# Giving the third step's weight loads to the queue before the last head's inverses and output moves

### Which function is being tuned?

```python
def _attn_ref(q, k, v, centroids):          # q, k, v: (2, 8, 768, 64)
    ...
    mask = q_assign[:, :, :, None] == k_assign[:, :, None, :]
    scores = scale * np.matmul(q, k.transpose(0, 1, 3, 2))
    scores = np.where(mask, scores, -1000000000.0)
    scores = scores - np.max(scores, axis=-1, keepdims=True)
    attn = np.exp(scores)
    attn = attn / (np.sum(attn, axis=-1, keepdims=True) + 1e-09)
    return np.matmul(attn, v).astype(np.float32)

def _moe_ref(x, w_in, w_out):               # x: (1536, 512), w_in: (512, 2048)
    h = x @ w_in
    g = np.maximum(h, 0.0) + np.log1p(np.exp(-np.abs(h)))
    return (g @ w_out).astype(np.float32)

def _moe2_ref(x, w_in, w_out):
    h = x @ w_in
    relu6 = np.clip(h + 3.0, 0.0, 6.0)
    g = h * relu6 / 6.0
    return (g @ w_out).astype(np.float32)
...
x = np.ascontiguousarray(attn_out.transpose(0, 2, 1, 3)).reshape(B * S, H * D)
x = _moe_ref(x=x, **moe_kwargs)
return _moe2_ref(x=x, **moe2_kwargs)
```

### What was edited?

SyncE gives the loads of step 2 (`w_in` in two parts, the first of its two `w_out` rows) after the loop over the heads but ahead of head 15's inverses and output moves, instead of behind them. The load of `w_out` row block 3 stays behind them. The loop over the steps then starts at k = 1. The waits ahead of each load are the same.

```diff
--- before.py
+++ after.py
@@ -470,16 +470,7 @@
                     place_k(sp, n + 2)
                 if n + 4 < NH:
                     load_qk(n + 4)
-            inverses_out(NH - 1)
-            inverses_in(NH - 1)
-            move_output(NH - 1)
-
-            def store(e):
-                for m in range(NT):
-                    sp.wait_ge(y_ready, NT * (e - 2) + m + 1)
-                    sp.dma_start(out_v[NT * (e - 2) + m], y_out[:, m]).then_inc(stored, 16)
-
-            for k in range(LAST_STEP):
+            def weights_of_step(k):
                 if k + 2 < LAST_STEP:
                     sp.wait_ge(a_ready, A_PARTS * (k + 1))
                     load_w_in(k + 2, 0)
@@ -488,6 +479,25 @@
                     if q < 2 * LAST_STEP:
                         sp.wait_ge(w_out_ready, q - 1)
                         load_w_out(q)
+
+            sp.wait_ge(a_ready, A_PARTS)
+            load_w_in(2, 0)
+            load_w_in(2, 1)
+            sp.wait_ge(w_out_ready, 1)
+            load_w_out(2)
+            inverses_out(NH - 1)
+            inverses_in(NH - 1)
+            move_output(NH - 1)
+            sp.wait_ge(w_out_ready, 2)
+            load_w_out(3)
+
+            def store(e):
+                for m in range(NT):
+                    sp.wait_ge(y_ready, NT * (e - 2) + m + 1)
+                    sp.dma_start(out_v[NT * (e - 2) + m], y_out[:, m]).then_inc(stored, 16)
+
+            for k in range(1, LAST_STEP):
+                weights_of_step(k)
                 if k == 3 * STEPS:
                     store(2)
             store(3)
```

### What did one profiled run look like?

The page is one execution under the profiler, slowest core; times in us unless marked ns, Lnnn a source line. Parts: engine busy times, 40 slices in busy tenths (PEclk is TensorE's granted clock), DMA queues, the critical chain, the costliest instruction groups (busy, mean ns, idle before and its releaser), DMA issues.

```text
span 750.5 us, 13200 instructions
## 1 busy us (share of the span) xinstructions
PE 741.2 (99%) x4374; PEld 680.6 (91%) x4374; DVE 533.3 (71%) x790; ACT 520.8 (69%) x1061; POOL 552.7 (74%) x492
## 2 busy tenths in 40 slices
PE   9999999999999899999999999999999999999998
PEld 7899999999989798999999999999898998989987
DVE  5898988988987478685567867665767764565543
ACT  5788888888887677878797787765555556454533
POOL 6446659779749799797768989767987777775740
PEclk9999999999999899999999999999999999999999
DMA  7478677678760411221211312121121223212002
GB/s 207 109 180 191 160 176 190 161 178 206 168 179 23 130 57 57 62 95 60 69 57 56 97 58 72 57 97 60 56 71 57 79 76 142 70 57 94 33 29 85
DMA packets 43475, 76.19 MB, mean 102 GB/s; under 512 B 8560, under 2 KB 14928, under 8 KB 43408
## 3 DMA queue, kind: packets, MB, share of 16 engines
q1 hardware_dynamic: 43264, 75.05, 36.0%
q10 hardware_dynamic: 144, 0.30, 0.1%
HBM read 47.64 MB, written 4.67 MB: 70 GB/s over the span
## 4 chain that ended last, share of the span: by engine, by line
PE 95%; DVE 2%; ACT 1%; issue 1%; DMA 0%; SPq 0%; POOL 0%; DVEq 0%; ACTq 0%; POOLq 0%
PE s_ps L1358 10%; PE s_ps L1360 10%; PE s_ps L1359 10%; PE o_ps L1327 9%; PE pt_ps L1307 8%; PE s_ps L1293 5%; PE s_ps L1295 4%; PE pt_ps L1414 3%; PE pt_ps L1415 3%; PE pt_ps L1413 3%; PE s_ps L1380 2%; PE s_ps L1250 2%; PE s_ps L1415 2%; PE s_ps L1414 2%; PE s_ps L1381 2%; PE s_ps L1382 2%
## 5 line engine op out<-in xcount | busy, mean ns | idle before, releaser
L646 POOL TENSOR_TENSOR a_lo<-w_in_raw,a_hi 128x512 fp32r<-128x512 f32 x96 | 124.0, 1305 | 67.3 <-ACT a_hi L909 66.7
L1358 PE MATMUL s_ps<-b_hi,a_hi 128*128 128x384 f32 x448 | 151.1, 337 | 2.4 <-ACT x L817 1.9
L1360 PE MATMUL s_ps<-b_hi,a_lo 128*128 128x384 f32 x448 | 150.6, 336 | 0.0
L1359 PE MATMUL s_ps<-b_lo,a_hi 128*128 128x384 f32 x448 | 150.5, 336 | 0.0
L1167 DVE TENSOR_TENSOR hid_lo<-hid,hid_hi 128x384 fp32r<-128x384 f32 x128 | 124.1, 989 | 2.1 <-ACT hid_hi L895 1.4
L652 POOL TENSOR_TENSOR w_out_lo<-w_out_raw,w_out_hi 128x512 fp32r<-128x512 f32 x64 | 92.1, 1439 | 36.3 <-ACT w_out_hi L918 36.1
L1071 DVE TENSOR_TENSOR p_lo<-pt_ps,p_hi 128x512 fp32r<-128x512 f32 x144 | 99.1, 688 | 20.7 <-ACT p_hi L800 16.0
L800 ACT ACTIVATE p_hi<-pt_ps 128x512 fp32r<-128x512 f32 x144 | 85.8, 596 | 30.2 <-PE pt_ps L1307 30.2
L1065 DVE TENSOR_REDUCE neg_max<-s_ps 128x1 f32<-128x768 f32 x96 | 91.1, 949 | 0.7
L1358 PEld LDWEIGHTS s_ps<-b_hi,a_hi 128*128 128x128 f32 x448 | 84.5, 189 | 4.3 <-issue 3.2
L791 ACT ACTIVATE probs<-s_ps,neg_max 128x768 f32<-128x768 f32 x96 | 86.3, 899 | 1.1 <-DVE neg_max L1065 1.1
(11 more groups left out here) (191 smaller groups left out, 1854.6 us busy)
## 6 DMA issues: line engine op xcount, KB each, us to landing
w_in_raw<-in_w_in SPq DMA_DIRECT2D x64, 256.0 KB, 3.2
w_out_raw<-in_w_out SPq DMA_DIRECT2D x64, 256.0 KB, 2.6
qk_raw<-in_qk SPq DMA_DIRECT2D x16, 384.0 KB, 3.7
v_raw<-in_v SPq DMA_DIRECT2D x16, 192.0 KB, 3.8
kb<-qk_lo SPq DMA_DIRECT2D x16, 192.0 KB, 3.0
inv_all<-inv_dram SPq DMA_DIRECT2D x16, 192.0 KB, 3.5
o_low<-o_sb SPq DMA_DIRECT2D x16, 192.0 KB, 3.2
out_y<-y_out SPq DMA_DIRECT2D x12, 256.0 KB, 2.6
```

The source lines that it names most:

```text
L646: pool.tensor_tensor(lo[:, 2 * part:2 * part + 2], raw[:, part % 2], hi[:, 2 * part:2 * part + 2].bitcast(f32), ALU.subtract).then_inc(a_r ...
L1358: pe.matmul(dst, a_h[:, a, d], b_h[:, b, d], start=opens and d == 0, stop=False, skip_group_check=True)
L1359: pe.matmul(dst, a_h[:, a, d], b_l[:, b, d], start=False, stop=False, skip_group_check=True)
L1360: last = pe.matmul(dst, a_l[:, a, d], b_h[:, b, d], start=False, stop=d == 1, skip_group_check=True)
```

### How fast was the old version?

| what | value |
|---|---|
| time before, median of 3 (lowest, highest) | 750.76 us (750.39, 750.91) |
| profiled execution: its own time, its span | 752.22 us, 750.5 us |
| busy share of the span: PE, DVE, ACT, POOL | 99%, 71%, 69%, 74% |
| chain of work that ended last, share of PE | 95% |
| idle time of PE that the waits list, whole span | 1.9 us at L1358 for ACT x L817; 1.4 us at L1380 for DVE hid_lo L1167; 1.0 us at L1224 at the start; 0.5 us or less at each other |
| granted TensorE clock, mean | 0.993 |
| granted clock in the windows of 1 us from 253 to 259 us | 0.50 in each |
| granted clock in the windows 280 to 500 and 500 to 700 us | 1.00, 1.00 |

### What was expected?

TensorE was taken to bound the kernel; 2.0 us gained at its stalls reach the end, with the clock uncertain: gain about 3.7 us without a dip, 1.0 with an equal one. Predicted 748.6 us, range 747.0 to 750.1.

### What happened to the run time?

The kernel needs nearly the same time, 0.17% less.

The changed kernel takes 749.44 us (median of 14 runs, 748.53 to 751.09), the kernel before beside it 750.70 us (14 runs, 749.90 to 751.88). The ratio is 0.9983 with a 95% interval of 0.9976 to 0.9989: 1.26 us or 0.17% less. The profiled executions have spans of 747.1 and 750.5 us, 3.4 us apart, which overstates it: ScalarE's copy of step 0's first product stands at 238.46 us before and at 236.81 after. That is 1.65 us apart already ahead of anything that the change moves. It comes from the start-up: one of VectorE's first row maxima stands at 19.74 us before and at 18.11 after, 1.63 us apart, and the windows from 10 to 20 us show a mean granted clock of 0.83 before and 1.00 after. So times inside the profiles are counted from that copy wherever two kernels are compared.

A forecast was written before the change was run, and what follows sets the result against it.

The forecast's parts named there:

- the first half of the chain: Step 1: loads given at about 239.3 us, ScalarE's rounding starts at about 248.2, its chain comes 2.0 us forward, 1.85 us stall closes.
- the first matmul on hidden values: TensorE in step 1: waits about 2.2 us instead of 1.20, then starts this matmul at about 253.8 instead of 255.77 us.
- From there nothing holds it up, so these 2.0 us reach the end.: TensorE from its first matmul on hidden values in step 1: no further waits, so the whole 2.0 us are gained.
- the clock: Half speed from about 252.4 to 259.3 us cost 1.75 us from 255.77 on; without it the gain is about 3.7 us.
- an equally long dip of the clock: Clock falls over the same time: 5.5 us of bound work at half speed cost 2.75 us, leaving 1.0 us of gain.
- a dip of half the length: Clock near step 1's new stall falls for half as long, leaving a gain of about 2.0 to 2.7 us.
- The case of a slower kernel: Clock falls after the new stall for 10 us or so, costing 5 us against 1.75; about 752.1 us; chance 0.04 slower by over 0.2%.
- The chance of 0.62 for over 0.2%: Whole kernel: faster by over 0.2% with 0.62, within 0.2% with 0.34, slower by over 0.2% with 0.04.

### Why was the prediction right in direction and too large?

**The cause.** The change made the kernel 1.26 us (0.17%) faster because ScalarE had waited 2.50 us for step 2's weights ahead of the copy that TensorE needed for its third product of step 1. With the loads given 6.7 us earlier (at 239.29 instead of 246.01 us, where 1.65 us are added to the changed profile's time because its start-up was that much shorter), ScalarE waits for GpSimd's last low part only, and its copy came 1.92 us sooner. That this wait was the cause is shown without moving a load: with the kernel before's ScalarE only made to copy first and round the weights later, it took 748.99 us, 1.56 less than the 750.55 beside it. Some of that is a clock that fell less often. In profiles at full clock throughout (the kernel before with its stalls filled by small matmuls), from ScalarE's copy of step 0's first product to that of step 5's, the new order gained 0.98 us and the change 1.28.

**Right: the first half of the chain.** The prediction let the loads go at 239.3, the rounding start at 248.2 and ScalarE gain 2.0 us. Shifted by the 1.65 us of the start-up, the loads went at 237.64 + 1.65 = 239.29, the rounding started at 246.60 + 1.65 = 248.25, and the copy gained 1.92. The stall of 1.85 us closed, and head 15's moves held nothing up: GpSimd's sum that reads the moved output has no idle time before it.

**Mis-sized: the first matmul on hidden values.** It was put 2.0 us earlier, and came 1.47 us earlier (15.84 against 17.31 us from step 0's copy of its first product, from which these times are counted). So the new stall was 2.56 us and not the 2.2 that the prediction named. The prediction took VectorE's pair of low parts to last as before. It took 2.62 us instead of 2.08, as it now ran beside more of GpSimd's work on the weights; with GpSimd held back until the pair was made it took 1.54. The Trainium skill, "GPSIMD Engine Reference", section Specifications, says that GpSimd shares its SBUF interfaces with VectorE, with contention for VectorE instructions that have two SBUF inputs. The low parts have two, and the traces agree: one of them took 0.56 us with GpSimd idle and 2.22 us beside GpSimd's 128x768 sum.

**Failed: "From there nothing holds it up, so these 2.0 us reach the end."** This is the step that cost the forecast its size. Behind the first hidden matmul TensorE waited 0.81 us in step 2 and 0.50 us in step 3 for low parts, against 0.19 us before. These low parts are VectorE's, but GpSimd set when they were done. The prediction put what GpSimd does in these steps at nothing. It works there from step 1 to step 4 with no gap, and VectorE's pairs of low parts in steps 2 and 3 began inside one of its 128x768 instructions, took 3.16 and 2.76 us instead of 1.65 and 1.64, and ended 1.42 and 1.43 us after it. So TensorE could gain only what GpSimd gained. How soon GpSimd may begin this stretch depends on ScalarE's rounding of a `w_out` row block, and it began only 1.22 us sooner. At full clock (small matmuls on zeros in the stalls of both kernels) GpSimd began 1.27 us sooner, and the copy of step 5's first product came 1.28 us sooner. Moving one GpSimd sum of 2.2 us out of this stretch, so that step 2's pair ran behind the 128x768 instruction in 1.64 us, took the 0.81 us wait away, left 0.20 of the 0.50, and made the changed kernel 1.02 us faster still (748.42 against 749.44 us). Starting the hidden matmuls another 1.05 us sooner, by holding GpSimd back in step 1, gave only 0.17 us in the profile.

**Mis-sized: the clock.** The prediction priced the half-speed stretch of the kernel before at 1.75 us, and so a gain of 3.7 us if it went. In the profile it did go, and from step 0's copy to step 5's the changed kernel gained 79.48 - 77.54 = 1.94 us, not 3.7: 0.53 us were missing at the first hidden matmul, and the waits of steps 2 and 3, 1.12 us more than before, took most of the rest. With TensorE kept busy in both stalls of the kernel before, the clock held and the gain there was 0.67 us (750.03 against 750.55 us in the medians, which is not certain). Half speed in step 1 was partly free, as TensorE at full speed ran into the waits of steps 2 and 3. Over all runs the clock still falls often in the changed kernel: in 5 of 14 runs the mean clock was 0.999 or above, with times of 748.53 to 749.80 us; the other nine had 0.995 to 0.998 and 749.20 to 751.09 us. The kernel before had 7 of 29 at 1.0, of 749.78 to 750.55 us. Among runs of 0.999 or above alone, which were not all timed side by side, the change is worth 750.09 - 748.60 = 1.49 us at the median; in the changed kernel the nine runs with a lower clock took 749.68 us, 1.08 more. The Trainium skill, "TensorE: Matmul & The Clock Gate", Part 1, says that the gate goes by how busy the array has been and that its window runs free of the kernel, so the same kernel meets it at different moments. The runs agree: one kernel showed mean clocks from 0.995 to 1.0. Where in an untraced run the clock fell is not recorded.

**The range and the chances.** 749.44 us lies in 747.0 to 750.1, 0.84 us above the 748.6 named: the gain of 1.26 us lies between the prediction's case of an equally long dip of the clock (1.0 us) and that of a dip of half the length (2.0 to 2.7 us). That it lies between them bears neither case out, as both count on the 2.0 us that did not reach the end. The case of a slower kernel, by its own terms (10 us at half speed, 5 us against 1.75, with 2.0 gained), ends at 752.0 us and not at 752.1; no run here showed so long a dip. The chance of 0.62 for over 0.2% rested on the 2.0 us reaching the end; the gain is 0.17%, and the interval of 0.11% to 0.24% does not settle on which side of 0.2% it lies.

### What carries over to other kernels?

A load that comes late costs what the engine that waits for it keeps from others: look at what stands behind the waiting instruction in that engine's order. Giving the load earlier and putting the waiting instruction later are two cures for the same wait. Count a gain at a stall only as far as the next engine that works without a gap lets it through; here TensorE was 99% busy by the profile, but in steps 2 and 3 it waited for VectorE, and VectorE for the end of GpSimd's long instructions, though neither reads the other's result there. When work moves in time, read anew what it runs beside: VectorE's pair of low parts took 1.54 us without GpSimd and 2.62 beside it, and a low part of GpSimd's took 1.29 us behind that pair and 1.58 beside it.

### What had not been expected

- VectorE's instructions with two inputs took up to four times as long beside GpSimd: a low part 0.56 us without it and 2.22 us beside a 128x768 sum, a hidden value 0.56 and 1.92 us.
- In steps 2 and 3 of five profiles, the time at which VectorE's pair of low parts was done followed the end of a GpSimd instruction by 1.41 to 1.43 us, although the pair does not read what that instruction writes.
- Half a clock for 6.8 us cost 0.67 us in the profiles, as at full clock TensorE met waits that it did not have at half.
- Moving the same 2.2 us of GpSimd's work gave 1.02 us in the changed kernel and nothing in the kernel before, by what it ran beside.
